# Attention steps of one kind taken two at once between the matmuls of a fused kernel

**Profile.** The page is one execution under the profiler, slowest core; times in us unless marked ns, Lnnn a source line. Parts: engine busy times, 40 slices in busy tenths (PEclk is TensorE's granted clock), DMA queues, the critical chain, the costliest instruction groups (busy, mean ns, idle before and its releaser), DMA issues.

```text
span 788.7 us, 15897 instructions
## 1 busy us (share of the span) xinstructions
PE 769.3 (98%) x6492; PEld 703.2 (89%) x6492; DVE 426.5 (54%) x781; ACT 274.4 (35%) x655; POOL 229.9 (29%) x268
## 2 busy tenths in 40 slices
PE   5799999999999999999999999999999999999998
PEld 5699999999999999999999999997888888888886
DVE  5978654434643344553443332467578575666654
ACT  5665422222123223223222221456333434423322
POOL 5266653143343224334223313003111111111111
PEclk9999999999999999999999999999999999999999
DMA  9882440220440121251010001632003002010010
GB/s 195 234 261 52 86 104 2 53 59 2 86 87 31 24 43 47 49 94 46 14 25 31 2 13 52 249 105 84 1 0 108 1 0 81 1 54 0 1 54 27
DMA packets 115912, 48.49 MB, mean 61 GB/s; under 512 B 95616, under 2 KB 104832, under 8 KB 115840
## 3 DMA queue, kind: packets, MB, share of 16 engines
q1 hardware_dynamic: 115840, 47.49, 23.6%
HBM read 38.03 MB, written 9.44 MB: 60 GB/s over the span
## 4 chain that ended last, share of the span: by engine, by line
PE 95%; DVE 2%; ACT 1%; issue 1%; DMA 0%; POOL 0%; POOLq 0%; SPq 0%
PE psY L936 27%; PE psH L919 27%; PE psH L970 12%; PE psY L989 12%; PE psA L952 6%; PE psA L852 2%; PE psA L824 2%; PE psA L776 1%; PE psA L803 1%; PE psA L835 1%; PE psA L789 1%; PE psA L862 1%; DVE mixin L1471 1%; PE psA L878 0%; PE psA L870 0%
## 5 line engine op out<-in xcount | busy, mean ns | idle before, releaser
L1534 DVE SCALAR_TENSOR_TENSOR h_lo<-psH,h_hi 128x288 fp32r<-128x288 f32 x128 | 58.1, 454 | 224.3 <-ACT h_hi L1247 224.3
L936 PE MATMUL psY<-h_hi,w_hi 128*128 128x288 f32 x512 | 160.2, 313 | 0.0
L919 PE MATMUL psH<-xc_hi,w_hi 128*128 128x288 f32 x512 | 155.6, 304 | 2.8 <-DVE xc_lo L1409 2.8
L919 PE MATMUL psH<-xc_lo,w_hi 128*128 128x288 f32 x512 | 151.8, 296 | 0.0
L919 PE MATMUL psH<-xc_hi,w_lo 128*128 128x288 f32 x512 | 151.7, 296 | 0.0
L936 PE MATMUL psY<-h_hi,w_lo 128*128 128x288 f32 x512 | 150.7, 294 | 0.0
L936 PE MATMUL psY<-h_lo,w_hi 128*128 128x288 f32 x512 | 150.7, 294 | 0.0
L1247 ACT ACTIVATE h_hi<-psH 128x288 fp32r<-128x288 f32 x128 | 52.5, 410 | 239.1 <-PE psH L919 239.1
L750 POOL TENSOR_TENSOR relu_k<-relu_k 128x512 f32<-128x512 f32 (+1 forms) x40 | 38.8, 969 | 251.1 <-ACT relu_k L1210 251.1
L936 PEld LDWEIGHTS psY<-h_hi,w_hi 128*128 128x128 f32 x512 | 96.0, 188 | 5.5 <-issue 2.7
L919 PEld LDWEIGHTS psH<-xc_hi,w_hi 128*128 128x128 f32 x512 | 96.9, 189 | 4.4 <-issue 3.1
(11 more groups left out here) (171 smaller groups left out, 1371.1 us busy)
## 6 DMA issues: line engine op xcount, KB each, us to landing
w_raw<-in_moe_w_ch_dram SPq DMA_DIRECT2D x8, 1024.0 KB, 7.8
v_win<-in_v_dram SPq DMA_DIRECT2D x84, 56.0 KB
x_scratch<-x SPq DMA_DIRECT2D x8, 576.0 KB, 3.5
out_dram<-gate SPq DMA_DIRECT2D x18, 256.0 KB, 2.2
raw<-in_q_dram SPq DMA_DIRECT2D x112, 36.0 KB, 2.2
raw<-in_k_dram SPq DMA_DIRECT2D x96, 36.0 KB, 1.9
v_raw<-in_v_dram SPq DMA_DIRECT2D x12, 288.0 KB
x_sh<-x_scratch SPq DMA_DIRECT2D x3, 1026.0 KB, 5.8
```

The source lines that it names most:

```text
L919: ins = mm(psH[:, m % 2, 0:N], ws[a][:, kt, f * P:(f + 1) * P], xx[bb][:, kt], start=(kt == 0 and i == 0), stop=(kt == KT - 1 and i == 2))
L936: ins = mm(psY[:, d, 0:N], ws[a][:, f, d * P:(d + 1) * P], hs[bb][:, m % 2], start=(f == 0 and i == 0), stop=(f == NF1 - 1 and i == 2))
L1534: nc.vector.scalar_tensor_tensor(out=h_lo[:, m % 2], in0=psH[:, m % 2, 0:N], scalar=0.0, in1=h_hi[:, m % 2].bitcast(F32), op0=ALU.max, op1 ...
```

**Timings so far.**

- median of 3 runs: 791.48 us
- profiled execution: 790.87 us, its span 788.7 us
- TensorE products busy: 769.3 us (98%)
- VectorE busy: 426.5 us (54%)
- ScalarE busy: 274.4 us (35%)
- GpSimd busy: 229.9 us (29%)
- chain that ended last: PE 95%, DVE 2%, ACT 1%, issue 1%
- granted TensorE clock: full in each fortieth of the span

**Reference program.**

```python
def attention(q, k, v):                 # (4, 8, 576, 64)
    # coarse: means of groups of 4 positions, softmax over all 144 groups
    out_d = sm_attn(mean4(q), mean4(k), mean4(v))
    # local: softmax over |pos_i - pos_j| < 4
    scores = where(abs(i - j) < 4, scale * q @ k.T, -1e9)
    return repeat4(out_d) + softmax(scores) @ v

x = attention(q, k, v)                  # as (4, 576, 512)
# first layer
xn = (x - mean(x)) / sqrt(var(x) + 1e-6) * g_ln
x = x + relu(xn @ w_ch1) @ w_ch2        # 512 -> 2048 -> 512
# second layer, x_prev: x one position later
xk = mu_k * x + (1 - mu_k) * x_prev
xr = mu_r * x + (1 - mu_r) * x_prev
out = sigmoid(xr @ w_r) * (relu(xk @ w_k)**2 @ w_v)   # 512 -> 1024 -> 512
```

**Modification.** The steps S of windows 0 and 1, AV of windows 1 and 2, and both halves of OD become one step each in the units behind the first. A paired step writes both parts into the psA pair side by side and signals once; the readers on the other engines still take one window at a time (OD is read by one copy). Waits that counted windows now count steps. `probT` gets two places. The table of slots is new. Ahead of `mixin` a padding is computed so that `mixin` and `mix0_hi`, `mix0_lo` (the even tiles' input) begin at 128 bytes past a multiple of 256.

```diff
     LATER = [(2, "Sd", 0), (4, "Sd", 1),
-             (6, "S", 0), (7, "PdT", 0), (9, "S", 1), (10, "OD", 0), (11, "PdT", 1), (12, "S", 2), (13, "OD", 1),
-             (14, "PT", 0), (16, "AV", 0), (17, "PT", 1), (19, "AV", 1), (20, "PT", 2), (22, "AV", 2), (24, "M", 0)]
+             (6, "PdT", 0), (8, "S", 0), (10, "PdT", 1), (12, "S", 2), (13, "OD", 0),
+             (14, "PT", 0), (16, "AV", 0), (17, "PT", 1), (19, "PT", 2), (21, "AV", 1), (24, "M", 0)]
+
+    TOGETHER = {("S", 0): (0, 1), ("AV", 1): (1, 2), ("OD", 0): (0, 1)}
+
+    def parts_of(kind, u, n):
+        return TOGETHER.get((kind, n), (n,)) if u else (n,)
+
     OWN = [(0, "V", 0), (8, "R", 0)]
...
+    DVE_WORK = {("Sd", 0): [("top_d", 0, 0), ("sum_d", 0, 2)], ("Sd", 1): [("top_d", 1, 0), ("sum_d", 1, 2)],
+                ("S", 0): [("mask", 0, 0), ("mask", 1, 0), ("sum_p", 0, 3), ("sum_p", 1, 4)],
+                ("S", 2): [("mask", 2, 0), ("sum_p", 2, 3)],
+                ("AV", 0): [("x_out", 0, 0)], ("AV", 1): [("x_out", 1, 0), ("x_out", 2, 0)],
+                ("M", 0): [("centre", 0, 0), ("lo_x", 0, 1)], ("V", 0): [("var", 0, 0)]}
...
-        sb(L, "before_mix", [P, (-nc.sbuf_base % LINE) // 4])
+        sb(L, "before_mix", [P, (LINE - nc.sbuf_base % (2 * LINE)) % (2 * LINE) // 4])
...
-        probT = sb(ctx, "probT", [P, 8 * GU])
+        probT = sb(ctx, "probT", [P, 2, 8 * GU])
...
         def wait_step_out(eng, j):
             kind, u, n = steps[j]
+            n = parts_of(kind, u, n)[-1]
             if kind in ("Tk", "Tq"):
...
+        def local_place(kind, u, n, cols):
+
+            i = place_of[kind, u, n]
+            at = parts_of(*steps[i]).index(n) * KT * cols
+            return pairs[pair_at(i)][:, :, at:at + KT * cols].rearrange("p a (j c) -> p a j c", c=cols)
...
             def scores(u, n):
                 i = place_of["S", u, n]
-                w = NW_U * u + n
...
                 wait_bank_out(pe, i)
-                for j in range(KT):
-                    for par in range(2):
-                        rows = slice(D * par, D * par + D)
-                        for bl in range(BLOCKS):
-
-                            q0, nq = n * W + bl * BQ, (RB if bl + 1 < BLOCKS else BQ)
-                            k0 = first_key(w, bl)
-                            ins = mm(pairs[pair_at(i)][RB * bl:RB * bl + nq, par ^ bl, j * KB:(j + 1) * KB], qT[rows, j, q0:q0 + nq],
-                                     kT[rows, j, k0:k0 + KB], start=True, stop=True, skip_group_check=True)
+                for part in parts_of("S", u, n):
+                    w = NW_U * u + part
+                    place = local_place("S", u, part, KB)
+                    for j in range(KT):
+                        for par in range(2):
+                            rows = slice(D * par, D * par + D)
+                            for bl in range(BLOCKS):
+
+                                q0, nq = part * W + bl * BQ, (RB if bl + 1 < BLOCKS else BQ)
+                                k0 = first_key(w, bl)
+                                ins = mm(place[RB * bl:RB * bl + nq, par ^ bl, j], qT[rows, j, q0:q0 + nq],
+                                         kT[rows, j, k0:k0 + KB], start=True, stop=True, skip_group_check=True)
                 ins.then_inc(s_done, 1)
```

More of the change, by code:

```diff
@@ L90, in fused_kernel, with count_of, count_by @@
     steps = [x[0:3] for x in FIRST] + [x[1:] for x in later]
-    place_of = {x: i for i, x in enumerate(steps)}
+    place_of = {(kind, u, part): i for i, (kind, u, n) in enumerate(steps) for part in parts_of(kind, u, n)}
+    def count_of(kind, u, n):
+        return sum(x[0] == kind for x in steps[:place_of[kind, u, n] + 1])
+    def count_by(kind, u):
+        return sum(x[0] == kind and x[1] < u for x in steps)
     turns = [x for x in steps if x[0] in ("Tk", "Tq")]
@@ L119, in steps_at @@
         return [x[1:] for x in later if x[0] == slot]
[L122 to L129, removed]
+    DVE_WORK = {("Sd", 0): [("top_d", 0, 0), ("sum_d", 0, 2)], ("Sd", 1): [("top_d", 1, 0), ("sum_d", 1, 2)],
[3 more added lines that the diff above has]
+                ("M", 0): [("centre", 0, 0), ("lo_x", 0, 1)], ("V", 0): [("var", 0, 0)]}
+    ACT_WORK = {("Sd", 0): [("exp_d", 0, 1)], ("Sd", 1): [("exp_d", 1, 1)],
+                ("S", 0): [("exp", 0, 2), ("exp", 1, 3)], ("S", 2): [("exp", 2, 2)],
+                ("PdT", 0): [("pdt_out", 0, 0)], ("PdT", 1): [("pdt_out", 1, 0)], ("OD", 0): [("od_out", 0, 0)],
+                ("PT", 0): [("pt_out", 0, 0)], ("PT", 1): [("pt_out", 1, 0)], ("PT", 2): [("pt_out", 2, 0)],
+                ("M", 0): [("hi_x", 0, 0), ("square", 0, 1)], ("R", 0): [("rs_out", 0, 0)]}
+    POOL_WORK = {("Sd", 0): [("norm_d", 0, 2)], ("Sd", 1): [("norm_d", 1, 2)],
+                 ("S", 0): [("sub", 0, 0), ("sub", 1, 0), ("norm", 0, 3), ("norm", 1, 4)],
+                 ("S", 2): [("sub", 2, 0), ("norm", 2, 3)],
+                 ("AV", 0): [("x_sum", 0, 0)], ("AV", 1): [("x_sum", 1, 0), ("x_sum", 2, 0)],
+                 ("M", 0): [("sq_sum", 0, 2)], ("V", 0): [("rstd", 0, 0)]}
     def work_at(table, slot):
-        found = [(lag, what, u, n) for s, kind, u, n in later for what, lag in table.get(kind, []) if s + lag == slot]
+        found = [(lag, what, u, x) for s, kind, u, n in later for what, x, lag in table.get((kind, n), []) if s + lag == slot]
         return [x[1:] for x in sorted(found, key=lambda x: x[0])]
@@ L382, in wait_step_out @@
             elif kind == "OD":
-                eng.wait_ge(od_out, 2 * u + n + 1)
+                eng.wait_ge(od_out, count_of("OD", u, n))
             elif kind == "PT":
@@ L422, in turned_place @@
         def turned_place(kind, u, n):
-            i = {("PT", 1): 1, ("PdT", 1): 2}.get((kind, n), 0) if u == 0 else 0
-            return probT if i == 0 else probT_first[:, i - 1]
+            i = {("PT", 1): 2, ("PdT", 1): 3}.get((kind, n), 0) if u == 0 else n % 2
+            return probT[:, i] if i < 2 else probT_first[:, i - 2]
         def coarse(tile, u, n):
@@ L516, in load_window @@
                 if w >= NW_U + 2:
-                    sp.wait_ge(av_done, w - 1)
+                    sp.wait_ge(av_done, count_of("AV", (w - 2) // NW_U, (w - 2) % NW_U))
                 signal = vw_in[w if w < NW_U else NW_U + (w - NW_U) % 2]
@@ L591, in _ @@
                 for kind, u, n in steps_at(slot):
-                    if kind == "AV" and NW_U * u + n + 2 < NWIN:
-                        load_window(NW_U * u + n + 2)
+                    for part in parts_of(kind, u, n):
+                        if kind == "AV" and NW_U * u + part + 2 < NWIN:
+                            load_window(NW_U * u + part + 2)
                 if slot >= SLOTS and slot % SLOTS == 1:
@@ L596, in _ @@
                 if slot == SLOTS * (NU - 1) + 2:
-                    sp.wait_ge(av_done, NWIN)
+                    sp.wait_ge(av_done, count_by("AV", NU))
                     sp.wait_ge(x_made, NWIN)
@@ L656, in v_sum @@
                 if b >= 1:
-                    pool.wait_ge(od_done, 4 * b)
+                    pool.wait_ge(od_done, count_by("OD", 2 * b))
                 r = v_sum_slot(b, g)[0:GU].rearrange("p h (t d) -> p h t d", d=D)
@@ L795, in values_d @@
                 pe.wait_ge(vd_made, 4 * (u // 2 + 1))
-                pe.wait_ge(pdt_out, 2 * u + n + 1)
+                pe.wait_ge(pdt_out, 2 * u + parts_of("OD", u, n)[-1] + 1)
                 wait_bank_out(pe, i)
-                pt = turned_place("PdT", u, n)
-                for j in range(2):
-                    for par in range(2):
[L801 to L804, removed]
+                for part in parts_of("OD", u, n):
+                    pt = turned_place("PdT", u, part)
+                    for j in range(2):
+                        for par in range(2):
+                            for kh in range(2):
+                                at = par * 4 * GU + (2 * j + kh) * GU
+                                ins = mm(pairs[pair_at(i)][D * par:D * par + D, 0, (2 * part + j) * GU:(2 * part + j + 1) * GU],
+                                         vd[0:GU, kh, 2 * (2 * part + j) + par, :], pt[0:GU, at:at + GU],
+                                         start=(kh == 0), stop=(kh == 1), skip_group_check=True)
                 ins.then_inc(od_done, 1)
@@ L840, in values @@
                 i = place_of["AV", u, n]
-                w = NW_U * u + n
-                pe.wait_ge(pt_out, w + 1)
-                wait_vw(pe, w)
+                for part in parts_of("AV", u, n):
+                    pe.wait_ge(pt_out, NW_U * u + part + 1)
+                    wait_vw(pe, NW_U * u + part)
                 wait_bank_out(pe, i)
[L845 to L853, removed]
+                for part in parts_of("AV", u, n):
+                    vw = vw_slot(NW_U * u + part)
+                    pt = turned_place("PT", u, part)
+                    place = local_place("AV", u, part, BQ)
+                    for j in range(KT):
```

(31 more changed lines are left out.)

**Outcome.** The kernel now needs 2.0% more time.

The changed kernel took 808.38 us (median of four runs, 805.12 to 809.90), against 791.75 us for the kernel before in the same series: a ratio of 1.0202, 95% interval 1.0169 to 1.0236. It is 2.0% slower. The profiled execution took 808.9 us, its span 806.8 us.

A forecast was written before the change was run, and what follows sets the result against it. TensorE was taken to bound the kernel throughout, busy 98% of the span. The terms summed to 791.5 - 6.7 - 1.0 + 14.2 = 798 us; the prediction was 797.5 us, range 793 to 801.

The forecast's parts named there:

- The wait behind the doubled scores: First layer, slot 8: the row-scale spread waits 2.0 us for the second window's mask, seven times, adding 14.2 us.
- What pairing saves: First layer, three places in seven units: leaving and re-entering the big products once, not twice, saves 21 x 0.32 = 6.7 us.
- The shift of the even tiles: Second layer, even tiles: 192 products at 394 ns against 389 ns in odd tiles, saving 1 us.
- I expect no new wait there: First layer, the other attention steps: at least a run of products stays between them, so no new wait.

The follow-up runs named there:

- R apart: Changed kernel with the spread of the row scales one slot earlier (7, in the first unit 9): 788.04 us, ratio 0.9952 to the kernel before.
- the stop alone: Kernel before, unpaired, spread of the row scales directly behind the second scores step, that window's mask computed three times: 819.38 us, ratio 1.0345.

**Why the prediction had the direction and the wait right and left out the clock.**

The main cause: the change puts the doubled scores step and the spread of the row scales into one slot, on one PSUM pair. TensorE stops there for 2.03 us in each of seven units, 14.2 us in all, and in the profiled execution its clock falls to half behind five of the seven stops. With the spread moved one slot earlier, and all the pairing kept, the kernel took 788.04 us instead of 808.38: 20.3 us hang on that one placement, 14.2 us of them are the waits, and the other 6.1 us are put to the clock. Against 791.5 us before, the rest of the change is a gain of 0.5%. The forecast of 797.5 us was 10.9 us too low.

**The wait behind the doubled scores: right.** The prediction summed mask, maximum and mask to 2.0 us and 14.2 us in seven units. The profile has 14.2 us, seven times, 2.03 each. That it is this chain and nothing else is shown by the kernel with both masks taken before the maxima: one maximum of 0.62 us fewer stood in the chain, and its waits were 1.38 us, 9.6 us in all. It took 797.5 us.

**What pairing saves: right.** The forecast gave 0.32 us for leaving and re-entering the big products, 6.7 us in all. Measured, two steps against one pair: scores 1.62 to 1.27 us, values 1.60 to 1.27, coarse values 1.78 to 1.39, and a unit without waits is 62.25 us long instead of 63.29, so 7 x 1.04 = 7.3 us. The page TensorEngine Tiling (Array Packing) of the Trainium skill says under Key Properties that a change of the tiling mode drains TensorE. The trace agrees in kind: the scores on 64 x 64 tiles start 0.22 us behind the last big product, where big products follow each other in 0.13 us.

**The shift of the even tiles: right.** Forecast 1.0 us. The pitch fell from 0.232 to 0.227 us, for 192 products 1.06 us; alone the shift measured 0.8 us (interval 0.2 to 1.7 us), and in the profiled executions the time from the first product down of the second layer to the end went from 248.35 to 247.30 us.

**The granted clock: left out, and this is the step that failed.** The sum priced a stop at its own length. In the changed kernel's profile five of the seven stops were followed by a stretch at the half level (1.2 instead of 2.4 GHz), in which the pitch of the products was 0.24 instead of 0.13 us, at 1.54 us each: 7.7 us in that execution, and one more at the entry of the second layer (1.6 us). The pairing is not what does it: with the pairing kept and the stop gone the clock was full from 57 us to the end of the first layer, and with stops of 2.16 us (the first 3.27 us) and no pairing it fell behind four of seven stops, and the kernel took 819.4 us, 27.9 more than before for 16.2 us of waits. Nor does every stop do it: at 1.38 us none of seven did in the one execution profiled, and the mean granted clock of 0.998 and 0.996 in two others leaves room for one or two falls, so that a stop of that length is safe is not shown. The price by falls fits other executions of the changed kernel only roughly: the one with a mean granted clock of 0.996, at most two falls, took 805.12 us, 3.8 us less than the profiled one with six, where four falls fewer would be 6.2 us. The page TensorE: Matmul & The Clock Gate of the Trainium skill says, under What's actually happening, that the clock has just two levels and is set by how busy the array has lately been; the 0.24 and 0.13 us agree with two levels near 1 to 2.

**"I expect no new wait there": wrong, by 3.2 us.** Twice TensorE waited for the value windows (1.23 and 1.40 us), and once 0.58 us for the bank at a coarse scores step. The paired values step at slot 21 needs two windows in the two places of `v_win`, and the second is loaded only once the values step of slot 16 has freed its place. The chain of the changed kernel ahead of the first such wait shows its loads standing behind 8 + 1 + 8 other issues on one queue:

```profile
206.18 3.80 SPq L533 DMA_DIRECT2D raw<-in_k_dram  x8
210.03 0.55 SPq L541 DMA_DIRECT2D v_raw<-in_v_dram  x1
210.62 3.88 SPq L533 DMA_DIRECT2D raw<-in_q_dram  x8
214.55 2.61 SPq L552 DMA_DIRECT2D v_win<-in_v_dram  x4
...
218.95 1.15 PE L889 MATMUL psA<-probT,v_win 56*64 56x48 f32 x64 [1.23 <-DMA v_win<-in_v_dram]
```

The four window loads leave from 214.55 us and the step starts at 218.95. An earlier place of these loads in the queue was not tried, so this cause is read from the trace and not shown by a run.

**The balance of the profiled executions.** 14.2 (stops) + 7.7 (five falls at 1.54) + 1.6 (the fall at the entry of the second layer) + 3.2 (other waits) - 7.3 (pairing) - 1.1 (even tiles) = 18.3 us, and the spans differ by 806.8 - 788.7 = 18.1 us. The price of the sixth fall is measured: from the first product down of the second layer to the end the changed kernel took 248.88 us, and the one with both masks first, which has no fall there, 247.26 us. That the sum comes so close is in part luck, as start-up alone differs by 1.2 us between executions: the first spread of row scales starts at 58.76 us in the kernel before and at 59.96 us in the one with the shift alone. Whether the change brings the sixth fall is not shown.

**What to carry to other kernels.**

When a schedule is repacked, list for each entry the one that stands directly ahead of it on the same PSUM bank, ties of the sort included: two entries in one slot have nothing between them to hide the reader of the first. Merging small steps to save departures from the big products is worth about 0.35 us each here, and one stop of 2 us undoes six of them before the clock is counted. Price a stop on an otherwise full TensorE at its length plus a share of the clock's fall, and look at the granted clock behind each stop, since "busy" hides it.

**What the runs showed of the hardware that was not expected.**

A stop of 2.03 to 2.16 us on a TensorE that is otherwise full was followed by the half clock in nine of thirteen cases in the first layer of two kernels, at about 1.5 us each and twice 3 us; one stop of 3.27 us was not; stops of 1.38 us in none of seven, in one execution. The stop of 1.9 to 2.1 us at the entry of the second layer stands in every kernel; in the profiles of the changed kernel, of the one with R apart and of the one with the stop alone the clock fell behind it, in the other three it did not. What decides between the cases is left open.

The products of 512 columns had a pitch of 0.232 us with the padding of the kernel before and 0.227 us with their moving operand 128 bytes further, at 128 past a multiple of 256: 2.4% less. With no other edit in the kernel the time fell by 0.8 us. Products of 256 columns kept 0.119 us in both.
